# The first expert tile's down product moved ahead of the second tile's up product

## The edit

On TensorE, up_e(0) turns the first half of the first tile's activations in the middle of its second half; then comes down_first, which has the second half's turning and turn_x(1) inside, and its eight products with w2's low part at its end. up_e(1) follows it, and turn_h(1) comes right after turn_x(2). On DVE the token numbers come ahead of low_first(0), and then low_first, the first tile's low_h by halves and low_x(1) come ahead of the tiles' experts; tiles_known is counted in two steps. ScalarE takes ReLU and the high copy by halves for the first tile, ahead of high_x(1).

```diff
@@ TensorE
+                        if t == 0 and n == 1 and b == in_blocks // 2 - 1:
+                            turn_h_half(0, 0)
...
+            def down_first():
+                blocks = [(slice(f * P, (f + 1) * P), *weights(1, part + f // 2, slice(
+                    f % 2 * d_model, (f % 2 + 1) * d_model))) for f in range(ff_blocks)]
+                pe.wait_ge(first_w2_hi, part)
+                for f, (blk, hi, lo) in enumerate(blocks):
+                    if f == ff_blocks // 2:
+                        turn_x(1)
+                    if f % (ff_blocks // 2) == 0:
+                        pe.wait_ge(h_lo_done, f // (ff_blocks // 2) + 1)
+                    nc.tensor.matmul(y_ps[0], y_hi[:, blk], hi, start=(f == 0), stop=False)
+                    nc.tensor.matmul(y_ps[0], y_lo[:, blk], hi, start=False, stop=False)
+                    if f == 1:
+                        turn_h_half(0, 1)
+                for f, (blk, hi, lo) in enumerate(blocks):
+                    pe.wait_ge(w2_lo_done, f // 2 + 1)
+                    done = nc.tensor.matmul(y_ps[0], y_hi[:, blk], lo, start=False, stop=(f == ff_blocks - 1))
+                done.then_inc(down_e_done, 1)
...
-                if 1 <= t < slot_tiles:
+                if 2 <= t < slot_tiles:
                     turn_h(t - 1)
                 if t == 1:
                     pe.wait_ge(tiles_known, 1)
+                if t == 2:
+                    pe.wait_ge(tiles_known, 2)
...
-                if t + 1 < slot_tiles:
+                if t == 0:
+                    down_first()
+                elif t + 1 < slot_tiles:
                     turn_x(t + 1)
...
-                elif t >= 1:
+                elif t >= 2:
                     down_e(t - 1, *gone)
@@ VectorE
-            low_first(0)
             dve.wait_ge(slots_done, 1)
             then(nc.vector.tensor_reduce(ids[:], slot_ps[:, 0:slot_tiles, :], AX.X, ALU.add))
             nc.vector.tensor_scalar(source_rows[:], ids[:], -float(P), 0.0, ALU.add, ALU.max).then_inc(sources_ready, 1)
+            low_first(0)
+            low_first(1)
+            low_h_half(0, 0)
+            dve.wait_ge(rows_squared, tiles)
+            for i in range(ring):
+                dve.wait_ge(rows_stored[i], 16 * len(range(i, tiles, ring)))
+            low_first(2)
+            low_h_half(0, 1)
+            low_first(3)
+            low_x(1)
...
-            low_x(1)
             shift_logits()
-            low_first(1)
-            low_h(0)
...
-            low_first(2)
-            low_first(3)
@@ ScalarE
             high_x(0)
-            relu(0)
+            for n in range(halves):
+                relu_half(0, n)
+                high_h_half(0, n)
             high_x(1)
-            high_h(0)
             split_next(0, 0, w1_hi_done, up_e_done, 0)
             act.wait_ge(shifted, 1)
             nc.scalar.activation(work[:], work[:], ACT.Exp).then_inc(exped, 1)
-            act.wait_ge(tiles_known, 1)
+            act.wait_ge(tiles_known, 2)
```

More of the change, by code:

```diff
@@ L1501, in up_e, with turn_h_half @@
                             find_tokens()
+                        if t == 0 and n == 1 and b == in_blocks // 2 - 1:
+                            turn_h_half(0, 0)
                     done.then_inc(up_e_done, 1)
+            def turn_h_half(t, half):
+                pe.wait_ge(relu_done, halves * t + half + 1)
+                if t >= 1:
+                    pe.wait_ge(h_lo_done, halves * (t - 1) + half + 1)
+                for i in range(ff_blocks // 2):
+                    f = half * ff_blocks // 2 + i
+                    done = nc.tensor.transpose(t_ps[:, half, i * P:(i + 1) * P], h[:, f * P:(f + 1) * P], ident[:])
+                done.then_inc(h_turned, 1)
             def turn_h(t):
                 for half in range(halves):
[L1506 to L1512, removed]
+                    turn_h_half(t, half)
+            def down_first():
[15 more added lines that the diff above has]
+                done.then_inc(down_e_done, 1)
             def down_e(t, expert, slot, first_half=True, second_half=True):
@@ L1792, in _, with low_h_half @@
             done.then_inc(tokens_picked, 1)
+            def low_h_half(t, n):
+                dve.wait_ge(h_hi_done, halves * t + n + 1)
+                nc.vector.tensor_tensor(y_lo[:, half_of(n)], t_ps[:, n, :], y_hi[:, half_of(n)].bitcast(F32),
+                                        ALU.subtract).then_inc(h_lo_done, 1)
             def norms_of_rows():
@@ L1838, in _ @@
             then(nc.vector.tensor_copy(tile_expert[:], expert_f[:]))
-            then(nc.vector.tensor_scalar(tile_slot[:], tile_expert[:], 1, 1, ALU.bitwise_and, ALU.bitwise_xor))
+            known = nc.vector.tensor_scalar(tile_slot[:], tile_expert[:], 1, 1, ALU.bitwise_and, ALU.bitwise_xor)
+            known.then_inc(tiles_known, 1)
+            dve.wait_ge(tiles_known, 1)
             others = [P, slot_tiles, experts - 1]
@@ L1877, in low_h @@
                 for n in range(halves):
-                    dve.wait_ge(h_hi_done, halves * t + n + 1)
-                    nc.vector.tensor_tensor(y_lo[:, half_of(n)], t_ps[:, n, :], y_hi[:, half_of(n)].bitcast(F32),
-                                            ALU.subtract).then_inc(h_lo_done, 1)
-            low_x(1)
+                    low_h_half(t, n)
             shift_logits()
-            low_first(1)
-            low_h(0)
-            dve.wait_ge(rows_squared, tiles)
-            for i in range(ring):
-                dve.wait_ge(rows_stored[i], 16 * len(range(i, tiles, ring)))
-            low_first(2)
-            low_first(3)
             split_next(0, 0, w1_hi_done, w1_lo_done)
@@ L2035, in relu, with relu_half, high_h_half @@
                 for n in range(halves):
[L2036 to L2039, removed]
+                    relu_half(t, n)
+            def relu_half(t, n):
+                act.wait_ge(up_e_done, halves * t + n + 1)
+                if t >= 1:
+                    act.wait_ge(h_turned, halves * t)
+                nc.scalar.activation(h[:, half_of(n)], he_ps[:, n, :], ACT.Relu).then_inc(relu_done, 1)
             def high_h(t):
                 for n in range(halves):
[L2044 to L2049, removed]
+                    high_h_half(t, n)
+            def high_h_half(t, n):
+                act.wait_ge(h_turned, halves * t + n + 1)
+                if t == slot_tiles - 1 and n == 0:
+                    act.wait_ge(down_e_half_done, 1)
+                elif t >= 1:
+                    act.wait_ge(down_e_done, t)
+                nc.scalar.activation(y_hi[:, half_of(n)], t_ps[:, n, :], ACT.Copy).then_inc(h_hi_done, 1)
             def scale(t):
```

## The computation

```
for e in range(E):                       # N, D, E, F = 2304, 512, 8, 1024
    mask = expert_idx == e
    h = np.maximum(x[mask] @ w1[e], 0.0)            # the up product
    out[mask] = gate_w[mask, None] * (h @ w2[e])    # the down product
```

## Baseline

| | |
|---|---|
| time, median of 3 | 997.07 us (997.04 to 998.36) |
| the profiled execution's own time | 998.28 us |
| its span | 996.3 us |
| PE busy | 976.1 us (98%) |
| DVE busy | 699.9 us (70%) |
| ACT busy | 612.8 us (62%) |

### Profiler output for the unedited kernel

One profiled execution on the slowest core, in us unless ns is written; L12 is line 12 of the kernel. 1 busy time (PEld: TensorE's weight loads), 2 busy tenths in 40 slices (PEclk: granted clock), 3 DMA queues, 4 the chain that ended last, 5 costly groups with the idle time before them and its releaser, 6 DMA issues.

```text
span 996.3 us, 24576 instructions
## 1 busy us (share of the span) xinstructions
PE 976.1 (98%) x8582; PEld 713.9 (72%) x8582; DVE 699.9 (70%) x1543; ACT 612.8 (62%) x1374; POOL 449.2 (45%) x525
## 2 busy tenths in 40 slices
PE   8899999999999999999999999989999999999997
PEld 5666666666666666557788888877888888888885
DVE  6888888888888889854899998989755323133111
ACT  6888888888888888746543443454755444244221
POOL 4877778877777888731222221151212111111101
PEclk9999999999999999999999999989999999999999
DMA  5544444444444435125000000236765515111100
GB/s 144 146 105 110 112 109 112 112 112 113 110 111 110 115 92 152 27 84 180 22 22 22 22 22 22 102 132 211 259 241 204 203 58 188 45 43 34 44 22 2
DMA packets 102321, 101.59 MB, mean 102 GB/s; under 512 B 50926, under 2 KB 71406, under 8 KB 102064
## 3 DMA queue, kind: packets, MB, share of 16 engines
q1 hardware_dynamic: 96976, 88.07, 30.1%
q0 software_dynamic: 4000, 11.28, 3.4%
q10 hardware_dynamic: 1216, 0.59, 0.2%
HBM read 74.73 MB, written 11.27 MB: 86 GB/s over the span
## 4 chain that ended last, share of the span: by engine, by line
PE 50%; ACT 1%; DVE 1%; issue 0%; DMA 0%; POOL 0%; POOLq 0%; DVEq 0%; ACTq 0%
PE wide_ps L1030 10%; PE wide_ps L1032 10%; PE wide_ps L1031 10%; PE o_ps L1030 5%; PE o_ps L1032 5%; PE o_ps L1031 5%; PE t_ps L1511 2%; PE t_ps L1394 1%; PE wide_ps L1469 1%; DMA x_in<-token_rows,source_rows 0%; PE wide_ps L1529 0%; ACT junk_sq L1926 0%; ACT w_split L1985 0%; DVE x_lo L1785 0%; ACT L1989 0%
## 5 line engine op out<-in xcount | busy, mean ns | idle before, releaser
L445 POOL TENSOR_SCALAR probs<-probs,shares,recips 128x576 f32<-128x576 f32 x286 | 232.6, 830 | 57.6 <-DVE recips L767 57.6
L924 ACT ACTIVATE probs<-wide_ps,lows 128x576 f32<-128x576 f32 x282 | 206.7, 738 | 48.5 <-DVE lows L741 46.2
L741 DVE TENSOR_REDUCE lows<-wide_ps 128x1 f32<-128x576 f32 x282 | 200.3, 751 | 6.3 <-PE wide_ps L620 3.2
L666 PE MATMUL pv_ps<-pt,values 128*64 128x512 f32 x576 | 155.4, 618 | 0.7 <-ACT x_t L984 0.4
L1328 POOL DMA_INDIRECT out<-junk,target_rows x25 | 29.5, 1179 | 253.7 <-ACT junk L2056 253.4
L774 DVE COPY pt<-t_pair 128x512 f32<-128x512 f32 x144 | 99.3, 690 | 43.3 <-PE t_pair L555 39.5
L555 PEld LDWEIGHTS t_pair<-ident,probs 64*128 64x128 f32 x2304 | 104.0, 139 | 34.9 <-issue 30.3
L555 PE MATMUL t_pair<-ident,probs 64*128 64x64 f32 x2304 | 123.6, 228 | 0.4 <-DVE pt L774 0.4
L1879 DVE TENSOR_TENSOR y_lo<-t_ps,y_hi 128x512 fp32r<-128x512 f32 x50 | 32.3, 686 | 92.3 <-ACT y_hi L2049 92.3
L919 ACT COPY pt<-t_pair 128x512 f32<-128x512 f32 x144 | 85.1, 591 | 15.5 <-PE t_pair L555 15.5
L1614 DVE SCALAR_TENSOR_TENSOR junk<-x_rows,emb 128x512 f32<-128x512 f32 x128 | 94.5, 792 | 0.1
(11 more groups left out here) (312 smaller groups left out, 2309.3 us busy)
## 6 DMA issues: line engine op xcount, KB each, us to landing
w_raw_e<-in_moe_w SPq DMA_DIRECT2D x60, 512.0 KB, 5.4
k_raw<-in_k SPq DMA_DIRECT2D x32, 256.0 KB, 2.9
q_raw<-in_q SPq DMA_DIRECT2D x30, 256.0 KB, 4.4
qt_hi<-qx_hi SPq DMA_DIRECT2D x60, 128.0 KB, 2.9
qt_lo<-qx_lo SPq DMA_DIRECT2D x60, 128.0 KB, 2.6
token_rows<-x_rows SPq DMA_DIRECT2D x18, 256.0 KB, 2.0
values<-in_v SPq DMA_DIRECT2D x32, 128.0 KB, 2.7
values<-in_v SPq DMA_DIRECT2D x64, 64.0 KB, 2.6
```

The lines of the kernel that those rows point to most:

```text
L445: nc.gpsimd.tensor_scalar(where, where, raises[:, par, s, c:c + 1], recips[:, par, s:s + 1], ALU.mult, ALU.mult).then_inc(norm_done if c e ...
L666: last = nc.tensor.matmul(pv_ps[rows(h), :], values[pair % 2][:, h, j, :], pt[i % 2][:, :, h * main // 2:(h + 1) * main // 2], start=(j == 0),
L741: nc.vector.tensor_reduce(lows[:, g % 2, s, c:c + 1], score_bank(g, s, c)[:, :, 0:part], AX.XY, ALU.max, negate=True).then_inc(low_done[c], 1)
L924: nc.scalar.activation(two_halves(probs(g, s)[:])[:, :, columns(c)], score_bank(g, s, c)[:, :, 0:part], ACT.Exp, bias=lows[:, g % 2, s, c: ...
```

## On the chip

The kernel needs nearly the same time, 0.24% more.

The changed kernel takes 1000.0 us (median of 13 runs, 999.5 to 1001.61) where the kernel before, on the same chips, takes 998.35 us (13 runs). The ratio is 1.0024, with a 95% interval of 1.0015 to 1.0033: slower by about 2.4 us. The means are that far apart; the medians, in runs that scatter by 2 to 3 us, only 1.65 us. The profiled execution took 999.71 us, with a span of 997.8 us against 996.3 us before.

A forecast was written before the change was run, and what follows sets the result against it. TensorE was taken to set the pace; filling its gap wins at best 1.5 us, but DVE, 3.5 us late, delays the third up product from 695.21 to 696.5 us: 1.3 us slower, 998.4 us, range 996.2 to 1001.0 us.

The forecast's parts named there:

- The gap: TensorE's waits of 0.75 and 0.77 us around the second tile's rows, to be filled by the down product: at best about 1.5 us won.
- The delay on DVE: DVE reaches the third tile's x_lo 3.5 us later, through the first low_first and two new waits for turned halves.
- The third up product: On TensorE, it was to start at 696.5 us, against 695.21 us before, held back by DVE's late x_lo.
- Behind it TensorE is dense again: Behind the third up product's start TensorE was to have no further wait, so no more loss would come.
- the sum of 1.3 us: The whole kernel was to be 1.3 us slower, from the later start of the third up product.
- its likeliest case: Whole kernel's time within 0.2% of the kernel before, chance 0.65.
- The risk of the clock: In the idle stretch of about 2 us before the third up product, TensorE's clock might fall, costing some 3 us; possible, not likely.
- The strongest way to the other side: low_first subtractions fill DVE's two waits, the third tile's x_lo isn't late, the whole gap is won: 995.6 us.

## Looking back

### Why the prediction was right in direction and short in size

**The main cause.** The change makes the kernel slower, at a ratio of 1.0024, because VectorE (DVE) comes 3.3 us later to the low part of the third tile's rows, its x_lo (22.17 us behind the start of the first up product, against 18.86 us), and 15.4 us of DVE work without a pause lie between that and the same step of the fourth tile, in both kernels. So the fourth up product starts 3.2 us late (38.47 against 35.26 us), and the last matmul 2.9 us late. With 1.7 us of that DVE work left out and nothing moved, the fourth up product came 1.7 us sooner, the last matmul 1.4 us, and the ratio was 1.0011. With 3.1 us of DVE work added to the kernel before, TensorE's order untouched, its fourth up product was late by 3.5 us (0.4 us of it by a gather that landed later). The ratio was 1.0047, of which 1.5 us are a fall of TensorE's clock.

**The gap, and the most that it could give.** The prediction said that TensorE waited twice, 1.5 us in all, around the second tile's rows, and that the down product would fill this. That held: both waits are gone. It is just not what sets the time.

**The delay on DVE.** The prediction added up the first low_first, 1.21 us, which had filled a wait, and two new waits for turned halves of about 1.1 us each, took off 0.4 us, and came to 3.5 us. These terms make 3.0 us; the rest has no source in it. The traces show 3.3 us: waits of 1.26 and 1.30 us for the halves and of 1.06 us for the token numbers, less one of 0.37 us that went. So the causes were right, and it was partly luck that the size came so near. With the two waits for the halves filled by small instructions, x_lo started 1.4 us sooner, and so did the fourth up product. The profiled execution gained the same 1.4 us at its end; the measured ratio, 1.0022 with an interval of 1.0013 to 1.0031, is too wide to confirm or deny it (1.6 us behind the kernel before, as the traces have it, would be 1.0016).

**The third up product.** It was to start 1.3 us late, and started 1.33 us late. The prediction took that for DVE's doing; by the traces it was a tie. The rows that ScalarE had copied were ready at 693.74 us and DVE at 693.87. This is TensorE's own share: the third tile's rows are turned only behind the down and the second up product, 20.76 us behind the first up product's start, and with DVE's waits filled it is this that holds x_lo back (DVE waits 0.79 us for it). With eight of the down product's matmuls moved behind that turning as well, x_lo started 0.9 us sooner, the fourth up product likewise, and the ratio was 1.0009.

**The step that failed** was "Behind it TensorE is dense again", and with it the sum of 1.3 us. It isn't: a wait of 1.62 us stands ahead of the fourth up product. The prediction never asked when the fourth tile's x_lo would come. In the kernel before it was just in time: the product started 0.28 us behind its end, where a product that waits for it starts 0.21 us behind. So DVE had less than 0.1 us to spare, and nearly all of its delay reached the product: with DVE work added to the kernel before, x_lo came 3.54 us late and the product 3.48 us. The 1.3 us by which the third up product is late don't add to this; they lie in the time that DVE needs anyway. They would be about what is left if DVE were quick: with the 1.7 us of DVE work left out, the last matmul ended 1.5 us behind the kernel before. And with the eight matmuls moved, the third up product started even earlier than in the kernel before, and the fourth waited 1.91 us. The size of the whole came out too small for that reason, 1.3 us against 2.4 us measured and 2.9 us in the traces. The measured time lies in the range of the prediction, but its likeliest case, a change within 0.2%, is not what was measured, though the interval reaches down to 1.0015. The Trainium skill, "Perfetto Trace Analysis", in its part on identifying performance opportunities, says that the most contended engine can change from one regime of a kernel to the next; the trace agrees, with DVE busy for 10.00 of the 10 us from 700 to 710 us and TensorE for 8.55.

**The wait ahead of the second up product**, 1.07 us, was not in the sum. The tiles' slots are known on DVE only at 684.84 us, and TensorE must read the tile's expert and slot from memory before it can address the weights: it did so from 684.9 us on, and its product started at 686.74 us, 1.9 us behind the slots. With the slots worked out sooner that wait was gone.

**The risk of the clock** did not come about: the granted clock is 1.00 at all three waits, the longest 1.62 us. It is real, though. Where DVE work was added to the kernel before, a wait of 2.78 us was followed by a granted clock of 0.50 for about 3.3 us, which cost 1.5 us more. The prediction had put some 3 us on such a fall, with no row behind the figure.

**The strongest way to the other side**, that the low_first subtractions would fill DVE's waits and the whole gap be won, failed on both counts: the waits are there, and none of the changed orders that were tried, at ratios from 1.0009 to 1.0022, was faster than the kernel before.

What stays open: the best of these orders is still 1.0 us behind the kernel before in the traces. The first low_first, 1.2 us, which filled DVE's wait for the token numbers and doesn't any more, is about that size, and with the eight matmuls moved DVE still waits 1.04 us there and 0.23 us for a half, against 0.37 us in all before. But it was not put back by itself, so this is argued and not shown.

### What to carry to other kernels

A gap on the fullest engine is worth what the next engines in line can follow: before moving work into it, measure on each in-order engine the distance from one tile's step to the next, and see whether it's already as long as the tile. A product that starts a few tenths behind its operand may have no wait in any list, and yet the engine that makes the operand has nothing to spare: a delay there goes through to the product. And what used to stand between two dependent steps is part of the schedule: moving it away exposes them. An edit that is to test a cause can bring in a pause of its own, so its timeline is read before its ratio is believed.

### What the runs showed of the hardware

- TensorE's granted clock stayed at 1.00 through single waits of 1.62 and 1.91 us; behind one of 2.78 us it fell to 0.50 for about 3.3 us. The first matmuls behind that wait still ran at full rate, and the fall came about half a microsecond into the product. Whether the length of the wait alone decides it isn't shown.
- Reading a value from memory took an engine's sequencer 0.3 to 0.5 us, and from the first read to the first instruction that used the values it was 1.8 us on TensorE (two values, 684.9 to 686.74 us, after the change) and 2.9 us on DVE (three values, 704.8 to 707.69 us, in the run that put the fourth tile's x_lo ahead of the w1 low parts). Of this 1.07 and 1.23 us were a pause of the engine, as earlier work ran meanwhile. On DVE the same three reads cost nothing in the other order, where they came during other work, from 698.7 us on.
